# Twelve rows of reciprocals carried through DRAM in place of a widened matrix transposed on TensorE

## The edit

For the first seven pairs the widened matrix and its six transposes are gone. The 128x12 reciprocals are transposed once, at step t = 0 of the next pair; ScalarE copies the twelve rows out of PSUM; SyncE stores them to a DRAM scratch, waits for that, and loads them back spread over 64 partitions for each of the two heads. VectorE multiplies by this SBUF tile: the first half at t = 5 of the pair's first head instead of t = 1, the second at the step where it was. The GpSimd split of the first half moves accordingly. The last pair keeps the widening and the six transposes. New semaphores (row_cp, row_st, row_ld) and the scratch row_store, of shape (8, 6, 2, 128) in fp32, are declared in lines left out here.

```diff
...
         pj = y_f[:, KT - 1, 0:P].rearrange("p (n m) -> p n m", n=2)
         ones = y_f[:, 0, 0:(P + HALF) // 2].bitcast(BF16)
         bit_low = y_f[0:D, KT - 1, 0:HALF]
+        rows = y_f[:, KT - 1, HALF:TOK]
         att = ExitStack()
...
             if i < 2:
                 return 2 * i + half + 1
-            return 4 * i - 2 + half
+            return 4 * i - 3 + half
         def inverse_read(i, c):
             if i >= PAIRS - 2:
                 return 4 * PAIRS - 3 + 2 * (i - PAIRS + 2) + c
-            return 4 * i + 5 + 3 * c
+            return 4 * i + 7 + c
         def tile_use(i, s, t, o):
             return "tile", 2 * QT * i + QT * s + t, o
...
                     for t in range(QT):
                         for o in range(2):
                             take(tile_use(i, s, t, o), (0, 1) if last(i, s) and t >= EARLY[0] else (0, 1, 2))
-                        if t == s and i:
-                            take(inverse_use(i - 1, s))
+                        if t == 0 and s == 0 and i:
+                            take(inverse_use(i - 1, 0))
                         if s == 0 and t in (2, 4) and i < PAIRS - 1:
                             take(bits_use(i + 1, t // 4))
                         if last(i, s) and t == EARLY[0] - 1:
...
             def next_pair(i):
+                if not opening(i):
+                    send_rows(i - 1)
                 wait(qk_lo, 2 * i + 4)
                 wait(s_ok, QT * (2 * i + 1))
                 spread_head(i + 1, 0)
...
                 load_v(i + 1, 1)
                 if not opening(i) and not (i >= WRES):
                     load_w(0, i, i)
+
+            def send_rows(i):
+
+                wait(row_cp, i + 1)
+                sp.dma_start(row_store[i].rearrange("t s p -> (t s) p"), rows[0:2 * QT, :]).then_inc(row_st, 16)
+                sp.wait_ge(row_st, 16 * i + 16)
+                if not opening(i):
+                    sp.wait_ge(r_ok, inverse_read(i - 1, 1))
+                for s in range(2):
+                    sp.dma_start(rwide[D * s:D * s + D, :, :],
+                                 row_store[i, :, s, :].partition_broadcast(D)).then_inc(row_ld, 16)
             def load_w(layer, f, w):
...
             next_pair(0)
             for i in range(1, PAIRS - 1):
                 next_pair(i)
+            send_rows(PAIRS - 2)
             for w in range(WRES, 2 * FT):
                 load_w(w // FT, w % FT, w)
...
                 elif kind == "bits":
                     pe.wait_ge(r_ok, bits_read(n, part))
                 else:
-                    pe.wait_ge(r_ok, inverse_read(n, part))
+                    pe.wait_ge(row_cp, n + 1)
             def bit_sums(i, half, n, bank=None):
...
                 if n == 1:
                     x.then_inc(bit_mm, 1)
-            def spread_inverse(i, c, bank=None):
-
-                if bank is None:
-                    bank = turn[bank_of[inverse_use(i, c)]]
-                    bank_read(inverse_use(i, c))
+            def inverse_rows(i):
+
+                bank_read(inverse_use(i, 0))
+                pe.wait_ge(inv_ok, i + 1)
+                tr(turn[bank_of[inverse_use(i, 0)]][0:2 * QT, 0:P], rinv[:].rearrange("p t s -> p (t s)"),
+                   ident).then_inc(bc_mm, 1)
+
+            def spread_inverse(c, bank):
+
                 if c == 0:
-                    pe.wait_ge(wide_ok, i + 1)
+                    pe.wait_ge(wide_ok, 1)
                 for m in range(OT):
                     x = tr(bank[:, m * P:(m + 1) * P],
                            rwide[:, OT * c + m, :], ident)
...
                     ahead(scores, i, s, t + 3)
                     if part and t in (0, 3):
                         probs_v(*part)
-                    if t == s and not opening(i):
-                        spread_inverse(i - 1, s)
+                    if t == 0 and s == 0 and not opening(i):
+                        inverse_rows(i - 1)
                     if s == 0 and t in (2, 3, 4) and not (i == PAIRS - 1):
                         for n in (range(2) if t == 4 else (t - 2,)):
                             bit_sums(i + 1, t // 4, n)
...
                     probs_v(PAIRS - 1, 1, 1, part)
                 pe.wait_ge(ptl_ok, lows(HEADS, 0))
                 for c in range(2):
-                    spread_inverse(PAIRS - 1, c, ps_t[:, c, :])
+                    spread_inverse(c, ps_t[:, c, :])
             def hidden(layer, c, f):
...
             def guard_sums(i):
                 act.wait_ge(ex_ok, QT * (2 * i + 2))
                 if not opening(i):
-                    act.wait_ge(wide_ok, i)
+                    act.wait_ge(bc_mm, i)
                 fn(rinv[:], rsum[:], ACT.Identity, bias=cst[:, 2:3]).then_inc(add_ok, 1)
             def high_probs(i, s, t):
...
                     bank = turn[bank_of[bits_use(i, half)]]
                 act.wait_ge(bit_mm, 2 * i + half + 1)
                 fn(bit_low, bank[D:P, 0:HALF], ACT.Copy, scale=-1.0).then_inc(bit_part, 1)
+
+            def copy_rows(i):
+                act.wait_ge(bc_mm, i + 1)
+                if not opening(i):
+                    act.wait_ge(row_st, 16 * i)
+                fn(rows[0:2 * QT, :], turn[bank_of[inverse_use(i, 0)]][0:2 * QT, 0:P], ACT.Copy).then_inc(row_cp, 1)
             def out_part(i, s, c):
...
             def head(i, s):
                 for t in range(QT):
+                    if t == 1 and s == 0 and not opening(i):
+                        copy_rows(i - 1)
                     high_probs(i, s, t)
                     if t == 2 and not first(i, s):
                         out_part(*before(i, s), 1)
...
             def normalise(i, c, bank=None):
                 if bank is None:
-                    bank = turn[bank_of[inverse_use(i, c)]]
-                dve.wait_ge(bc_mm, 2 * i + c + 1)
+                    dve.wait_ge(row_ld, 32 * i + 32)
+                    by = rwide[:].rearrange("p t q -> p (t q)")[:, half_cols[c]]
+                else:
+                    dve.wait_ge(bc_mm, PAIRS + c)
+                    by = bank[:, 0:HALF]
                 dve.wait_ge(xf_ok, 2 * (2 * i + 1) + c + 1)
                 dve.wait_ge(xl_ok, 2 * i + c + 1)
-                tt(y_a[:, 2 + c, :], x_f[:, c, :], bank[:, 0:HALF], ALU.mult).then_inc(r_ok, 1)
+                tt(y_a[:, 2 + c, :], x_f[:, c, :], by, ALU.mult).then_inc(r_ok, 1)
             def prologue():
                 nc.vector.memset(ones, 1.0).then_inc(warm_ok, 1)
...
                     ahead(row_max, i, s, t + 2)
                     if s == 0 and t in (4, 5) and not (i == PAIRS - 1):
                         bucket_bits(i + 1, t - 4)
-                    if t == s + 1 and not opening(i):
-                        normalise(i - 1, s)
+                    if t == 2 and s == 1 and not opening(i):
+                        normalise(i - 1, 1)
                     if t != AWAY:
                         low_probs(i, s, t)
+                    if t == 5 and s == 0 and not opening(i):
+                        normalise(i - 1, 0)
                     if last(i, s) and t == 3:
                         dve.wait_ge(s_ok, HEADS * QT)
                         dve.wait_ge(v_ok, HEADS)
...
                 tt(lo, whole, hi.bitcast(F32), ALU.subtract).then_inc(away_ok, 1)
             def widen_inverse(i):
-                done = held(2 * i)
                 wait(inv_ok, i + 1)
-                if not opening(i):
-                    pool.wait_ge(bc_mm, done)
+                pool.wait_ge(r_ok, inverse_read(i - 1, 1))
                 ts(rwide[:].rearrange("p t (s d) -> p (t s) d", s=2),
                    rinv[:].rearrange("p t s -> p (t s)").unsqueeze(2).broadcast_to([P, 2 * QT, D]), 1.0, 1.0,
                    ALU.mult, ALU.mult).then_inc(wide_ok, 1)
...
                         split_qk(i + 1)
                     if t == AWAY + 1:
                         away_probs(i, s)
-                        if s == 0 and not opening(i):
-                            out_high(i - 1, 0)
-                            out_low(i - 1, 0)
+                    if t == 1 and s == 1 and not opening(i):
+                        out_high(i - 1, 0)
+                        out_low(i - 1, 0)
                     if t == 5 and s == 0 and not (i == PAIRS - 1):
                         scale_code(i + 1)
                     if t == 5 - 2 * s and not last(i, s):
                         split_v(*following(i, s))
                     if t == 5 and s == 1:
-                        widen_inverse(i)
+                        if i == PAIRS - 1:
+                            widen_inverse(i)
                         if not opening(i):
                             out_high(i - 1, 1)
                             out_low(i - 1, 1)
```

More of the change, by code:

```diff
@@ L75, in constant_table, with build @@
     return t
-def build(nc, q, k, v, proj, w_in1, w_out1, w_in2, w_out2, coef_a, coef_b, table, out):
+def build(nc, q, k, v, proj, w_in1, w_out1, w_in2, w_out2, coef_a, coef_b, table, row_store, out):
```

(4 more changed lines are left out.)

## What the kernel has to compute

```
mask   = bucket(q) == bucket(k)
scores = where(mask, q @ k.T / sqrt(64), -1e9);  attn = exp(scores - max)
attn   = attn / (sum(attn) + 1e-9);              y = attn @ v          # [2, 8, 768, 64]
x = y as [1536, 512]
h = x @ w_in1 [512, 2048];  x = (h * tanh(softplus(h))) @ w_out1
h = x @ w_in2;  x = (cubic(h) / (1 + |b0||h| + |b1|h^2 + 1e-6)) @ w_out2
```

## The kernel as it stood

| quantity | value |
|---|---|
| time, median of 3 runs (lowest to highest) | 759.17 us (758.72 to 760.19) |
| profiled execution, its own time | 758.43 us |
| its span | 756.6 us |
| busy: PE / DVE / ACT / POOL | 749.0 / 669.9 / 586.3 / 605.4 us |
| granted TensorE clock | 1.0 of full speed |

### One profiled run, no edit

The page is one execution under the profiler, slowest core; times in us unless marked ns, Lnnn a source line. Parts: engine busy times, 40 slices in busy tenths (PEclk is TensorE's granted clock), DMA queues, the critical chain, the costliest instruction groups (busy, mean ns, idle before and its releaser), DMA issues.

```text
span 756.6 us, 11605 instructions
## 1 busy us (share of the span) xinstructions
PE 749.0 (99%) x3787; PEld 644.2 (85%) x3787; DVE 669.9 (89%) x754; ACT 586.3 (77%) x1067; POOL 605.4 (80%) x510
## 2 busy tenths in 40 slices
PE   8999999999999999999999999999999999999998
PEld 5999999999998788888888888888788888888886
DVE  6899898998977999999987989989999899859985
ACT  7889989989985777776655767788878887758874
POOL 6778898899746999889775899879988787648873
PEclk9999999999999999999999999999999999999999
DMA  6755765756600233000000012211200100010001
GB/s 188 185 120 146 181 161 121 195 135 148 167 2 1 76 91 100 13 1 1 1 0 1 1 57 83 76 43 55 79 1 1 56 0 1 1 55 2 1 0 56
DMA packets 36476, 49.24 MB, mean 65 GB/s; under 512 B 3865, under 2 KB 22553, under 8 KB 36417
## 3 DMA queue, kind: packets, MB, share of 16 engines
q1 hardware_dynamic: 36416, 48.51, 24.1%
HBM read 26.35 MB, written 3.15 MB: 39 GB/s over the span
## 4 chain that ended last, share of the span: by engine, by line
PE 61%; POOL 4%; DVE 2%; issue 1%; ACT 1%; POOLq 0%
PE bank L659 10%; PE bank L661 10%; PE bank L660 10%; PE bank L686 6%; PE bank L688 6%; PE bank L687 6%; PE bank L696 5%; PE bank L694 5%; PE bank L695 5%; DVE bank L1059 1%; POOL g_lo L1228 1%; POOL t_e L1220 1%; POOL t_g L1211 1%; POOL t_u L1206 1%; POOL x_lo L1241 0%
## 5 line engine op out<-in xcount | busy, mean ns | idle before, releaser
L1048 DVE RECIPROCAL bank<-t_d 128x512 f32<-128x512 f32 x48 | 160.9, 3352 | 12.6 <-ACT t_d L836 12.5
L1228 POOL TENSOR_TENSOR g_lo<-t_g,g_hi 128x512 fp32r<-128x512 f32 x95 | 123.9, 1305 | 60.0 <-ACT g_hi L862 60.0
L1059 DVE RECIPROCAL bank<-t_e 128x512 f32<-128x512 f32 x48 | 160.8, 3350 | 1.5 <-POOL t_e L1220 1.5
L946 DVE TENSOR_SCALAR_CACHE_REDUCE prob<-ps_s 128x768 f32<-128x768 f32 x96 | 90.8, 947 | 3.7 <-PE ps_s L530 1.3
L659 PE MATMUL bank<-x_hi,w_b 128*128 128x512 f32 x240 | 93.5, 390 | 0.4 <-DVE t_g L1056 0.4
L660 PE MATMUL bank<-x_lo,w_b 128*128 128x512 f32 x240 | 93.4, 389 | 0.0
L661 PE MATMUL bank<-x_hi,w_b 128*128 128x512 f32 x240 | 93.4, 389 | 0.0
L726 ACT ACTIVATE prob<-prob,nmax 128x768 f32<-128x768 f32 x96 | 89.8, 936 | 1.6 <-DVE prob L946 0.9
L836 ACT ACTIVATE t_d<-t_u,cst 128x512 f32<-128x512 f32 x48 | 34.8, 725 | 60.2 <-POOL t_u L1206 38.6
L862 ACT ACTIVATE g_hi<-t_g 128x512 fp32r<-128x512 f32 x96 | 60.0, 625 | 27.7 <-DVE t_g L1062 25.8
L1206 POOL TENSOR_TENSOR t_u<-t_u,t_e 128x512 f32<-128x512 f32 x48 | 63.0, 1314 | 16.0 <-ACT t_u L823 15.2
(11 more groups left out here) (169 smaller groups left out, 2160.6 us busy)
## 6 DMA issues: line engine op xcount, KB each, us to landing
w_raw<-moe_w_in_dram SPq DMA_DIRECT2D x32, 256.0 KB, 2.7
w_raw<-moe_w_out_dram SPq DMA_DIRECT2D x32, 256.0 KB, 2.7
q_raw<-q_dram SPq DMA_DIRECT2D x8, 384.0 KB, 4.8
k_raw<-k_dram SPq DMA_DIRECT2D x8, 384.0 KB, 5.0
v_raw<-v_dram SPq DMA_DIRECT2D x16, 192.0 KB, 3.9
qa<-q_hi SPq DMA_DIRECT2D x16, 192.0 KB, 3.0
out_dram<-w_raw SPq DMA_DIRECT2D x12, 256.0 KB, 2.1
qb<-q_hi SPq DMA_DIRECT2D x15, 192.0 KB, 2.6
```

Of the source, the lines that this page charges most:

```text
L946: nc.vector.tensor_scalar(prob[:, t % 3, :].rearrange("p (o k) -> p o k", o=2), ps_s[:, t % 2, :, 0:HALF], MASKED, FAR, ALU.min, ALU.min, ...
L1048: nc.vector.reciprocal(inverse[:, :], t_d[:]).then_inc(rc_ok, 1)
L1059: nc.vector.reciprocal(inverse[:, :], t_e[:, j, :]).then_inc(rc_ok, 1)
L1228: tt(g_lo[:, f % 4, :], t_g[:, f % 2, :], g_hi[:, f % 4, :].bitcast(F32), ALU.subtract).then_inc(gl_ok, 1)
```

## Measured

Change in run time: +1.3%.

The changed kernel takes 768.83 us (768.40 to 770.29, 4 runs) beside 759.33 us (758.72 to 760.19, 4 runs): a ratio of 1.0129, interval 1.0117 to 1.0141. It is slower by 9.5 us.

The account below looks back on a forecast made before the run. TensorE was taken to set the pace in the attention stage. Removing 0.65 us a pair in seven pairs gave about 4.5 us, less 0.4 us for other engines' steps: -4.1 us, about 755.1 us, range 753.6 to 758.6.

Parts of the forecast that it names:

- The sum: In seven of eight pairs, TensorE loses 0.65 us each, about 4.5 us; less 0.4 us, this gives -4.1 us.
- VectorE, 91% busy, mustn't be made to wait: In the attention stage, work leaving TensorE's stream shortens it as long as VectorE, at some 91%, isn't made to wait.
- The strongest way to the other side: Transfers queue, VectorE waits over 1 us at the first multiplication in seven pairs: about 763 us; chance of slower 0.10.
- the round trip: Store and loads between the row copy and first multiplication: about 9 us available, 6 to 9 needed; fits, barely if queue full.
- TensorE sets the pace: In a 40 us attention window TensorE is busy throughout, so what leaves its stream should shorten the stage.
- 0.13 us a pair for the small transpose: On TensorE, one block a pair replaces two groups of three transposes: about 0.13 us after, 0.78 us before.

## Afterwards

### Why the prediction was wrong

The main cause of the 9.5 us is that the change moved the second operand of VectorE's multiplication by the reciprocals from PSUM to SBUF, and that this multiplication, with both operands in SBUF, is held up until the GpSimd instruction under way has ended. The multiplication took 0.55 us before, and 1.10 us (first of a pair) and 1.25 us (second) after, in six of seven pairs. With the operand read from PSUM again (from a bank of probabilities, so that the division itself is left out), the first multiplication one low part earlier and the rest kept, transfers included, the kernel took 759.74 us, beside 759.29 us of the kernel before and 768.83 of the changed one.

- *The sum: six transposes less, one more, 4.5 us off, reduced by 0.4 for places where another engine sets the step.* The sum had no term for the multiplication: it counted which instructions went and came, and took the one that stayed as unchanged. This is the step that failed. The two multiplications measured 0.55 and 0.70 us more a pair, and the pair grew by 1.53 us, from 27.07 to 28.60. It is not the only one: with that loss undone the kernel took 759.74 us and not the 755.1 of the forecast, for the reason in the last point of this list.
- *VectorE, 91% busy, mustn't be made to wait.* The condition was right, and it was examined for late transfers only. The first multiplication was also put directly ahead of the sum of the output halves, for which TensorE waits. With only the second multiplication reading PSUM again the kernel took 764.44 us, so each of the two accounts for about half; the first one's half includes whatever its move by one low part is worth.
- *The strongest way to the other side: transfers queue late, VectorE waits for them, 763 us.* The direction was the one that came, by another mechanism. Without the store and the loads the kernel took 769.36 us, the full loss; no multiplication waited for a transfer, and a load landed 3.7 us after its issue. So the working of the round trip, which was to fit barely, held.
- *TensorE sets the pace, so what leaves its stream shortens the stage.* Right in direction and too large in size. With the six transposes and the widening taken out and nothing put in, the kernel took 755.94 us: 3.2 us less, where six blocks of 0.13 us in seven pairs are 5.5. The remaining 3.8 us between this and the changed kernel with a PSUM operand (759.74) belong to what stands there instead: the small transpose, its copy, the transfers and the first multiplication's new step. The forecast charged 0.13 us a pair for the small transpose and nothing for the bank that it holds. In the trace TensorE's weight loads pause for 0.84 us behind it, where they paused for 0.21 us behind the three transposes that it replaces; that this pause is the whole of the 3.8 us was not tested.

That the wait is GpSimd's doing, and not the cost of two SBUF operands, is shown by moving the first multiplication one step, into a stretch in which GpSimd stood idle: the same operands took 0.54 us, and the complete kernel 759.46 us. The traces of the changed kernel and of the four other kernels that read this operand from SBUF hold 49 such multiplications that began with 0.17 to 1.55 us left of a GpSimd instruction: each ended 0.39 to 0.42 us after that instruction. The other 14, which met at most 0.10 us of one, took 0.54 to 0.56 us. The Trainium skill, "SBUF — State Buffer", section "Who interferes with whom", says that a VectorE instruction with two SBUF inputs contends with a GpSimd instruction that reads SBUF, that the pair of ports which the two engines share is an exclusive lock, and that at most one SBUF input, outside the two-port modes, does not contend. The traces agree: 1.25 us beside 0.54 for the second multiplication with two and with one, each begun 0.46 to 0.48 us into the same GpSimd instruction of 1.30 us. The traces show the wait; no run here shows the ports.

### What to carry to other kernels

When a change moves an operand between PSUM and SBUF, price the instruction that reads it anew: look up which GpSimd instructions overlap its place, and add what is left of the one under way. Where the operand must lie in SBUF, put the instruction into GpSimd's idle time (here one step earlier gave back the 9.4 us), and keep it off the place right ahead of what TensorE waits for. Count also the PSUM bank that a new small instruction holds: here, in a rotation of three, TensorE paused behind it, and the gain of the removal did not show.

### What was not expected of the hardware

GpSimd pays as well: the instruction that came up while the multiplication stood or ran took 1.08 us instead of 0.91 us (64x768, behind the first), and 0.82 instead of 0.51 (128x384, behind the second). So one meeting is charged twice, once to each engine. And an excess costs differently by place. With the SBUF operand put into the kernel before, an excess of 0.65 us on the first multiplication and 0.06 on the second made a pair 0.27 us longer. At the changed kernel's places an excess of 0.55 and 0.70 us made it 1.44 us longer than with the operand in PSUM (28.60 beside 27.16). Where the first multiplication was one step earlier, an excess of 0.29 us on the second left the pair at 27.04 us.
